# Rows of a weight matrix reordered within DRAM during an earlier stage, against reordering them in every load

**Profiler page.** The page is one execution under the profiler, slowest core; times in us unless marked ns, Lnnn a source line. Parts: engine busy times, 40 slices in busy tenths (PEclk is TensorE's granted clock), DMA queues, the critical chain, the costliest instruction groups (busy, mean ns, idle before and its releaser), DMA issues.

```text
span 2402.7 us, 38815 instructions
## 1 busy us (share of the span) xinstructions
PE 2355.3 (98%) x15984; PEld 1971.2 (82%) x15984; DVE 1263.2 (53%) x2309; ACT 850.4 (35%) x1900; POOL 422.1 (18%) x344
## 2 busy tenths in 40 slices
PE   6999998799999999999999999999999999999999
PEld 5889997688888788888888888888888888888887
DVE  6887876777777655433443443443343333333344
ACT  5888886566666511111111111111111111111111
POOL 7878873000000100000000000000000000000000
PEclk9999998999999999999999999999999999999999
DMA  3221211200000101011010110100101101011013
GB/s 77 47 47 47 47 27 36 72 1 0 0 0 14 41 7 46 10 49 44 14 44 9 53 40 13 49 35 23 44 9 49 44 14 44 9 53 40 18 33 68
DMA packets 101905, 79.15 MB, mean 33 GB/s; under 512 B 76896, under 2 KB 83808, under 8 KB 99808
## 3 DMA queue, kind: packets, MB, share of 16 engines
q1 hardware_dynamic: 101744, 76.84, 11.0%
HBM read 71.81 MB, written 5.01 MB: 32 GB/s over the span
## 4 chain that ended last, share of the span: by engine, by line
PE 93%; DVE 2%; SPq 1%; ACT 1%; POOL 1%; issue 1%; DMA 1%; DVEq 0%; ACTq 0%; POOLq 0%
PE ex_h L88 46%; PE ex_y L88 45%; SPq L709 1%; PE ex_logits L88 1%; PE ex_y L510 1%; DVE at_X L451 0%; DMA de_stage<-w_in 0%; ACT at_Z L369 0%; DVE de_w_lo L781 0%; PE ex_logits L510 0%; ACT de_w_hi L721 0%; DVE de_hg L809 0%; DVE de_en L796 0%; DVE at_Z L454 0%; ACT at_T L369 0%
## 5 line engine op out<-in xcount | busy, mean ns | idle before, releaser
L1230 DVE SCALAR_TENSOR_TENSOR ex_r_lo<-ex_h,ex_r_hi 128x512 fp32r<-128x512 f32 x384 | 264.5, 689 | 929.7 <-ACT ex_r_hi L1109 929.3
L1109 ACT ACTIVATE ex_r_hi<-ex_h 128x512 fp32r<-128x512 f32 x384 | 229.8, 599 | 1285.0 <-PE ex_h L88 1285.0
L88 PE MATMUL ex_h<-x_hi,ex_w_lo 128*128 128x512 f32 x1152 | 448.1, 389 | 0.0
L88 PE MATMUL ex_h<-x_lo,ex_w_hi 128*128 128x512 f32 x1152 | 448.1, 389 | 0.0
L88 PE MATMUL ex_y<-ex_r_hi,ex_w_lo 128*128 128x512 f32 x1152 | 448.1, 389 | 0.0
L88 PE MATMUL ex_y<-ex_r_hi,ex_w_hi 128*128 128x512 f32 x1152 | 448.1, 389 | 0.0
L88 PE MATMUL ex_y<-ex_r_lo,ex_w_hi 128*128 128x512 f32 x1152 | 448.1, 389 | 0.0
L88 PE MATMUL ex_h<-x_hi,ex_w_hi 128*128 128x512 f32 x1152 | 448.1, 389 | 0.0
L1059 POOL TENSOR_TENSOR ex_w_lo<-ex_stage,ex_w_hi 128x512 fp32r<-128x512 f32 x90 | 115.8, 1288 | 1702.7 <-ACT ex_w_hi L1091 1664.7
L88 PEld LDWEIGHTS ex_h<-x_hi,ex_w_hi 128*128 128x128 f32 x1152 | 216.2, 188 | 45.1 <-issue 0.2
L88 PEld LDWEIGHTS ex_h<-x_hi,ex_w_lo 128*128 128x128 f32 x1152 | 216.2, 188 | 45.0
(11 more groups left out here) (154 smaller groups left out, 3313.5 us busy)
## 6 DMA issues: line engine op xcount, KB each, us to landing
ex_stage<-w_exp SPq DMA_DIRECT2D x15, 1536.0 KB, 6.2
ex_pb<-p_rows SPq DMA_DIRECT2D x90, 256.0 KB, 3.3
at_qT<-q_t SPq DMA_DIRECT2D x12, 512.0 KB, 3.8
at_k_in<-k SPq DMA_DIRECT2D x12, 384.0 KB, 3.7
out<-ex_stage SPq DMA_DIRECT2D x60, 64.0 KB, 1.9
de_stage<-w_out SPq DMA_DIRECT2D x8, 384.0 KB, 3.2
at_v_in<-v SPq DMA_DIRECT2D x12, 192.0 KB, 3.2
de_stage<-w_in SPq DMA_DIRECT2D x56, 32.0 KB, 1.8
```

What stands on the lines that cost most here:

```text
L88: return nc.tensor.matmul(out, lhsT, rhs, start=start, stop=stop)
L1109: nc.scalar.activation(r[0][:, j, :], h_bank[j][:], ACT.Relu).then_inc(hi_ready, 1)
L1230: nc.vector.scalar_tensor_tensor(out=r[1][:, j, :], in0=h_bank[j][:], scalar=0.0, in1=r[0][:, j, :].bitcast(F32), op0=ALU.max, op1=ALU.sub ...
```

**Timings so far.**

| | before |
|---|---|
| time, median of 3 runs | 2405.25 us (2404.19 to 2407.14) |
| the profiled execution: its time, its span | 2404.46 us, 2402.7 us |
| TensorE busy | 2355.3 us (98%) |
| VectorE busy | 1263.2 us (53%) |
| ScalarE busy | 850.4 us (35%) |
| DMA traffic | 79.15 MB, mean 33 GB/s |
| 410 to 502 us: ScalarE waits for a load of w_in before it makes the high part | 19.1 us, 5 times |
| 410 to 502 us: TensorE's weight load waits for the low part of a piece | 15.2 us, 6 times |

**Task.**

```python
# attention: B, H, S, D = 4, 8, 768, 48
y[:, :, t] = np.einsum('bhd,bhde->bhe', q[:, :, t], state)
v_old = np.einsum('bhde,bhd->bhe', state, kt)
state = state + bt[:, :, :, None] * np.einsum('bhd,bhe->bhde', kt, vt - v_old)
...
x = np.ascontiguousarray(attn_out.transpose(0, 2, 1, 3)).reshape(B * S, H * D)
# dense layer: x is 3072 x 384, w_in 384 x 2048, w_out 2048 x 384
h = x @ w_in
sp = np.where(h > 20.0, h, np.log1p(np.exp(np.minimum(h, 20.0))))
g = h * np.tanh(sp)
return (g @ w_out).astype(np.float32)
```

**Patch.** A DRAM buffer `w_rows` of w_in's size is added. 17 transfers from DRAM to DRAM copy the runs of rows of w_in into it in the attention's order: two behind each load of k from the third wave's on, one behind the last of them. The piece loads then read `w_rows`, one transfer each, after all moves are done, and ScalarE waits for one transfer a piece.

```diff
+    def sp_program(sp, move_rows, runs):
...
             if kind == "loadk" and n >= W:
                 sp.wait_ge(scaled, n - W + 1)
                 load_k(sp, n)
+                for i in (2 * (n - W), 2 * (n - W) + 1):
+                    if i < runs:
+                        move_rows(sp, i)
...
+    def move_rows(sp, i):
+        m, at, source, row, size = RUNS[i]
+        to, rows = [x.rearrange("p (f m c) -> p f m c", f=FC, m=MC) for x in (w_rows[at:at + size], w_in[row:row + size])]
+        sp.dma_start(to[:, :, m], rows[:, :, source]).then_inc(rows_moved, 16)
+
     def sp_program(sp):
+        sp.wait_ge(rows_moved, 16 * len(RUNS))
         for read in attention.inputs_read:
             sp.wait_ge(*read)
         for n, (t, i) in enumerate(pieces):
             if n >= 2:
                 sp.wait_ge(wlo_ready, n - 1)
-            if t == 1:
-                sp.dma_start(stage[n % 2][:], w_out[:, i * PIECE * CH:(i + 1) * PIECE * CH]).then_inc(staged[n % 2], 16)
-                continue
-            for m, at, source, row, size in RUNS:
-                sp.dma_start(stage[n % 2][at:at + size, :].rearrange("p (f m c) -> p f m c", f=PIECE, m=MC)[:, :, m],
-                             w_in[row:row + size, :].rearrange("p (f m c) -> p f m c", f=FC, m=MC)[
-                                 :, i * PIECE:(i + 1) * PIECE, source]).then_inc(staged[n % 2], 16)
+            sp.dma_start(stage[n % 2][:], (w_rows, w_out)[t][:, i * PIECE * CH:(i + 1) * PIECE * CH]).then_inc(staged[n % 2], 16)
...
-            act.wait_ge(staged[n % 2], 16 * sum(1 if pieces[x][0] else len(RUNS) for x in range(n % 2, n + 1, 2)))
+            act.wait_ge(staged[n % 2], 16 * (n // 2 + 1))
...
+        w_rows = nc.dram_tensor("w_rows", (P, DF * DM), F32, kind="Internal").ap()
...
-            attention.sp(sp)
+            attention.sp(sp, dense.move_rows, len(output_rows(H, D)))
```

More of the change, by code:

```diff
@@ L260, in load_q @@
         eng.dma_start(qT[n % W][:], q_t[n // W, n % W]).then_inc(loaded_q[n % W], 16)
-    def sp_program(sp):
+    def sp_program(sp, move_rows, runs):
         load_k(sp, 0)
@@ L631, in output_rows, with dense_programs @@
     return out
-Dense = namedtuple("Dense", "sp pool act dve pe h_read w2_read h_taken x_split")
+Dense = namedtuple("Dense", "sp move_rows pool act dve pe h_read w2_read h_taken x_split")
 BEGUN = 2
-def dense_programs(nc, s, at, attention, two, h_bank, y_bank, w_in, w_out, x_hi, x_lo, MC, N, F, H, D):
+def dense_programs(nc, s, at, attention, two, h_bank, y_bank, w_in, w_rows, w_out, x_hi, x_lo, MC, N, F, H, D):
     FC = F // P
@@ L666, in dense_programs @@
     staged = [s.sem(f"staged{i}") for i in range(2)]
-    two_ready, whi_ready, wlo_ready = s.sems("two_ready whi_ready wlo_ready")
+    two_ready, whi_ready, wlo_ready, rows_moved = s.sems("two_ready whi_ready wlo_ready rows_moved")
     h_done, e_ready, capped, n_ready, hn_ready, log_ready, rec_ready, g_ready, hi_ready, lo_ready = s.sems(
@@ L872, in w2_read @@
         return down_done, (NB - 1) * FC + f
-    return Dense(sp_program, pool_program, act_program, dve_program, pe_program,
+    return Dense(sp_program, move_rows, pool_program, act_program, dve_program, pe_program,
                  h_read, w2_read, lambda n: (hn_ready, NB * FC - R + n), lambda tb: (xlo_ready, (tb + 1) * MC))
@@ L941, in one_phase @@
         dense = dense_programs(nc, sd, lambda name, *a: at("de_" + name, *a), attention, two, h_bank, y_bank,
-                               w_in, w_out, x_hi, x_lo, MC, N, F1, H, D)
+                               w_in, w_rows, w_out, x_hi, x_lo, MC, N, F1, H, D)
         gate_loaded, ident_loaded, ghi_ready, glo_ready = s.sems("gate_loaded ident_loaded ghi_ready glo_ready")
```

**Effect.** The edit saved 0.7% of the run time.

The changed kernel takes 2388.5 us (median of 3, 2388.37 to 2388.88) where the kernel before takes 2405.25 us: a ratio of 0.993 with a 95% interval of 0.9916 to 0.9943, or 16.75 us less. The profiled spans are 2402.7 and 2386.7 us, 16.0 us apart.

A forecast was written before the change was run, and what follows sets the result against it. TensorE was taken to bound the kernel nearly everywhere, but to wait in this stretch; 12 us from four periods plus about 2 for the ends less 2 for bubbles left 12 us saved: 2393 us, range 2389 to 2399 us.

The forecast's parts named there:

- The wait for the loads bounds this stretch: Dense layer's first block: TensorE waits for w_in loads 11.2 us apart, needing 8.0 to 8.2 us; the wait should go.
- The moves are hidden in the attention: Attention, nine waves: 17 moves of up to 256 KB behind loads of k cost under 1 us in all.
- The danger: Attention: moves delay loads of k, v or q and GpSimd by 2.5 us in nine waves; 2415 us; slower: 0.04.
- The sum: Dense layer's first block: 12 us from four periods, about 2 from the ends, 2 off for bubbles, leaving 12 us.
- The period's price: Between w_in loads from 418.31 to 463.12 us: each of four periods saves 3.0 us, 12 us together.
- The ends: First piece at 418 us and last landing at 472 us: together save about 2 us more.
- The bubbles: Same stretch: VectorE, with the splits, runs about as fast as TensorE, so some bubbles stay; 2 us taken off.

**Why the gain was larger than forecast.**

The main cause of the gain: **in the dense layer's first block each load of w_in was issued as 17 transfers, which held SyncE's queue for 7.8 to 8.5 us inside a closed loop (issue, landing, high part made by ScalarE, low part made by VectorE, next issue), and five such loads made the block longer by 3.26 us each on average; the first block took 16.3 us less with one transfer a load, out of 16.75 us in all.** With the moves alone, and the 17 transfers kept, the kernel took 2406.2 us; with one transfer a load and no moves 2389.4 us, with both 2388.5 us.

Point by point:

- *The wait for the loads bounds this stretch (from the load at 418 us to the end of the first block), and goes:* right. The weight load's wait for low parts fell from 15.2 to 1.0 us, and TensorE does 46 matmuls in 10 us all through it.
- *The moves are hidden in the attention, under 1 us:* right. Without the moves the kernel with single loads took 2389.4 us, with them 2388.5 us. Even with all 17 just ahead of the piece loads the kernel took 2389.0 us.
- *The danger, that moves hold up loads of k by 2.5 us in each wave:* not so, because they stand behind k, and k is asked for early. The mechanism is real: with all 17 moves ahead of one load of k the kernel took 2395.2 us, since 12.4 us of issuing delayed k and GpSimd waited 6.2 us.
- *The sum, "four periods save 4 x 3.0 = 12 us, the ends of the stretch about 2 us more, and 2 us off because some bubbles will stay":* this is the step that failed, as three terms of a right mechanism that were mis-sized, all to the same side. It gave 12 us; 16.3 us were measured.
  - *The period's price.* I set the 11.2 us between two loads against the 8.0 to 8.2 us that TensorE takes for two steps. The loads of the changed kernel come at VectorE's pace, 7.92 us apart, since VectorE's low part sets the next one free. So a late load cost 3.26 us and not 3.0: 1.0 us over four loads.
  - *The ends.* I counted the distances between five loads, not the loads. Each load closes a loop of its own, the last too: with 17 transfers for the last load only, this stretch was 2.95 us longer, for the first only 3.30 us. The fifth load was worth 3.3 us by the average (2.95 us alone) where I gave 2: 1.3 us.
  - *The bubbles.* I took off 2 us because VectorE runs about as fast as TensorE. TensorE was full from 420 to 480 us, and idled 0.64 us at the end, waiting for VectorE's `x_lo`, against 0.16 us before. 2.0 us, less this half microsecond.

  1.0 + 1.3 + 2.0 = 4.3 us, the difference between 12 and 16.3. This split is arithmetic with one price for all five loads; the runs show the two single loads and the sum. The remaining 0.4 us between the stretch and the medians is less than these runs can tell apart.

VectorE's pace can be read from one step of the changed kernel's timeline (start us, us, engine, line, operation), from the end of one low part to the next:

```profile
429.39 0.95 DVE L784 TENSOR_TENSOR de_w_lo<-de_stage,de_w_hi 128x768 fp32r<-128x768 f32 x1
430.26 0.69 DVE L792 TENSOR_TENSOR de_g_lo<-de_hg,de_g_hi 128x512 fp32r<-128x512 f32 x1
430.87 0.42 DVE L797 TENSOR_SCALAR de_en<-de_en 128x512 f32<-128x512 f32 x1
431.32 0.69 DVE L799 SCALAR_TENSOR_TENSOR de_en<-de_en 128x512 f32<-128x512 f32 x1
432.15 0.69 DVE L806 TENSOR_TENSOR de_hg<-ex_h,de_en 128x512 f32<-128x512 f32 x1
432.75 0.68 DVE L812 TENSOR_TENSOR de_hg<-de_hg,de_rec 128x512 f32<-128x512 f32 x1
433.35 0.95 DVE L784 TENSOR_TENSOR de_w_lo<-de_stage,de_w_hi 128x768 fp32r<-128x768 f32 x1
```

433.35 - 429.39 = 3.96 us for a step, although the six operations sum to 4.12 us: most neighbours overlap by about 0.1 us. The kernel before has the same in its chain of waits, behind its last late load, and TensorE's time for a step a little later (start us, us, what):

```profile
477.28 0.87 DVE de_w_lo L781
...
481.23 0.87 DVE de_w_lo L781
...
505.89 2.04 PE ex_y L88 x9
507.93 2.04 PE ex_h L88 x9
```

VectorE, with its split, needs 3.95 us a step there and TensorE 2.04 + 2.04 = 4.08 us, so VectorE keeps up once the loads do; I had noted only that the two are close. They stay close: in the changed kernel the chain of waits from 418 to 485 us runs through VectorE's and ScalarE's operations. VectorE makes 17 steps in the stretch, while 66.15 us hold 16.2 of TensorE's.

The packets of 512 bytes were not slow to move: three transfers a load, all in such packets, took 2389.4 us. They had a part through the issues. One in pieces of 512 bytes held the queue 0.46 us, one in pieces of 3 KB 0.33 us, and with 16 transfers a load of the second kind the stretch was 5.07 us longer than in the changed kernel, not 16.28. TensorE's clock had no part in the gain. It was 0.83 in two stretches of 10 us before and 1.00 after, but five loads at issuing time plus 3.2 us less 7.92 us make 16.5 us without it, and the time from the last late load to the end of the stretch was 37.62 us with such a slow stretch in it and 37.66 us without, in the kernel with one late load.

On a second issuing engine the Trainium skill says (DMA: Bandwidth & Descriptors, section "Issuing engines are not separate DMA queues") that it saves only the sequencer's time to initiate the DMAs, "which is usually small relative to the DMA itself". The traces agree on the first part: with 8 of the 17 transfers issued by GpSimd, SyncE's queue was held 4.1 us a load in place of 7.8, and the kernel took 2395.4 us. They differ on the last: 17 issues took 7.8 us, and the data of the last were there 1.7 us after its issue began.

**What to carry to other kernels.**

Where a queue's issue stands in a closed loop with the engines that free its buffer, a load costs its issuing time plus the rest of the loop, less the pace of the next limit, and nothing below that: here up to 9 issues (4.1 us) were free and 17 (7.8 us) cost 3.3 us a load. An issue's own time counts as well as their number: 16 of 0.33 us cost a third of what 17 of 0.46 us did. Count the loads that are late, the last one included, not the distances between them, and take the new pace from the engine that will set it, start to start in the timeline. Rearranging data in DRAM once, during a stage whose queue is idle, buys single loads for nothing, if the moves stand behind what the stage needs soon. And a transfer's number of rows should not be one like 43, which leaves it to a single DMA engine: 48, 32, 16 and 8 rows were all right here.

**What the runs showed of the hardware.**

- A transfer's number of rows can decide over its speed. Nine transfers a piece of 48, 48 and 32 rows took 4.1 us to issue and were free; nine of 42 and 43 rows, with the same bytes in the same packets, took 10.2 us to issue, the last one's data took 7.2 us more from the start of its issue, and the kernel was slower than before the change (2436.5 us, against 2388.8 with the even rows). By the closing packets that the pages count, 43 rows went through one DMA engine, 42 through 14, 26 through 13, 25 through 5. The last two were not slow (0.38 us an issue).
- The time to issue one transfer was not one number: 0.33 us for 8 rows of 3 KB or for 128 rows of 3 KB, 0.38 us for 25 or 26 rows and 0.46 us for 16 to 128 rows in pieces of 512 bytes, 0.54 us issued by GpSimd, 0.6 us (two in a row) to 0.73 us (17 in a row) for the moves within DRAM, and for 42 or 43 rows 0.3 to 0.6 us for the first five of nine, 1.8 to 2.5 us for the last four.
- The last of a row of small transfers had landed 1.7 to 1.8 us after its issue began on SyncE's queue (17 in a row), and in four of five loads 3.3 to 3.7 us after it on GpSimd's (8 in a row), in the fifth 2.2 us.
- A granted clock of 0.83 over 10 us cost 1.6 us where TensorE was the limit (behind the first block, three executions), and nothing where it was waiting for loads in any case (in the first block of the kernel before).
